# Dynamic convolution and SwiGLU, tile 0: the gain vector as one row turned by TensorE, weights in halves, the convolution in two row halves, x turned into all three slots without copies

### What is the reference?

```python
w = weight_gen - np.max(weight_gen, axis=-1, keepdims=True)
w = np.exp(w)
w = w / (np.sum(w, axis=-1, keepdims=True) + 1e-09)
x_pad = np.concatenate([np.zeros((B, K - 1, D)), x], axis=1)      # causal, K = 7
idx = np.arange(S)[:, None] + np.arange(K)[None, :]
x_unf = x_pad[:, idx, :].reshape(B, S, K, H, group)               # H = 8 heads of 24
x = np.einsum('bshk,bskhg->bshg', w, x_unf).reshape(B * S, D)

rms = np.sqrt(np.mean(x * x, axis=-1, keepdims=True) + 1e-06)
xn = x / rms * rms_g
g, val = xn @ w_gate, xn @ w_val
out = (g * (1.0 / (1.0 + np.exp(-g))) * val) @ w_out
```

### What does the change do?

`rms_g` comes as one row of 192 numbers instead of five loads of one number a partition; GpSimd doubles parts of the row and three matmuls turn it into the columns of `gains`. `w_gate` and `w_val` come in halves of 768 columns, the first halves early. The convolution of tile 0 is made for token rows 0 and 1, then 2 and 3, and squares, inverse root and scaling follow in the same halves, all scaling on ScalarE. The scaled x is written twice side by side, so that TensorE's turns put every half of x in the partitions where a slot wants it. `xr_a`, `xr_b` and `gain_row` lie in the part of `taps` whose load now waits until the turns are done. An Exp on one number brings ScalarE's table load forward. `w_lo` is made in three parts: 256, 512 and 768 columns. The second part of the first taps comes on ScalarE's queue, behind the first halves of the weights. There are 33 and 10 turns without use instead of 50 and 30.

```diff
-    g_d = rms_g.rearrange("(d a) -> d a", a=1)
+    g_d = rms_g.rearrange("(a d) -> a d", a=1)
...
+        tail = taps[:, FIRST * J * H:, :].rearrange("p q k -> p (q k)")
+        xr_a = tail[:, 0:2 * J * DA].rearrange("p (j d) -> p j d", j=J)
+        xr_b = tail[:, 2 * J * DA:2 * J * D].rearrange("p (j d) -> p j d", j=J)
+        gain_row = tail[0:1, 2 * J * D:2 * J * D + 5 * DB]
...
-        def rest_first(odd):
-
-            return out_ps[odd * DB:odd * DB + DB, 2:4, 0:N // 4].rearrange("p m (q c) -> p q m c", c=DB)
+        def first_slot_to(slot, part):
+
+            return xT[:, 0, slot, part, :].rearrange("p (j m c) -> p j m c", m=2, c=DB)
+
+        def first_slot_of(slot):
+
+            banks = (up_ps[:, 1, :, :], out_ps[:, 2:4, :], out_ps[:, 0:2, :])[slot]
+            return banks[:, :, 0:N // 2].rearrange("p m (j c) -> p j m c", c=DB)
...
-        WARM_TURNS, KEEP_TURNS = 50, 30
-        FIRST_DONE = NORM + K + 1
+        WARM_TURNS, KEEP_TURNS = 33, 10
+        FIRST_HALF = K + 1
+        FIRST_DONE = NORM + 2 * FIRST_HALF
+        W_LOW = (0, 2 * P, F // 2, F)
...
+        def load_first_taps(engine, n):
+
+            a, b = FIRSTS[n]
+            engine.dma_start(taps[:, a * J * H:b * J * H, :].rearrange("p q k -> p (q k)"),
+                             wg_d[:, a * J:b * J, :].rearrange("p t c -> p (t c)")).then_inc(first_loaded[n], 16)
...
-            load_w(0)
-            load_taps(1)
-            load_w(1)
-            load_w(2)
+            for s in range(SLOTS):
+                load_w(s, 0)
             load_first(1)
             sp.dma_start(raw_out, w_out_d).then_inc(wo_loaded, 16)
+            for s in range(SLOTS):
+                load_w(s, 1)
             for c in (2, 3):
                 sp.dma_start(x_buf[:, c % 2, :, :], x_d[:, J * c - PAD:J * c + J, :]).then_inc(x_loaded[c % 2], 16)
+            sp.wait_ge(xT_done, 1)
...
-            inverse_rms(0)
+            pool.wait_ge(gains_loaded, 16)
+            nc.gpsimd.tensor_copy(gain_row[:, 0:DB], gain_row[:, 2 * DB:3 * DB]).then_inc(gains_spread, 1)
+            nc.gpsimd.tensor_copy(gain_row[:, 4 * DB:5 * DB], gain_row[:, 3 * DB:4 * DB]).then_inc(gains_spread, 1)
+
+            for m, done in ((0, rms_first), (1, rms_done)):
+                js = slice(m * J // 2, (m + 1) * J // 2)
+                pool.wait_ge(squared, (m + 1) * J // 2)
+                nc.gpsimd.tensor_tensor(mean_sq[:, js], sq_mean[:, js], eps_rms[:, js], ALU.add).then_inc(mean_done, 1)
+                pool.wait_ge(mean_done, m + 1)
+                nc.gpsimd.tensor_tensor(inv_rms[:, js], mean_sq[:, js], minus_half[:, js], ALU.pow).then_inc(done, 1)
...
+            def load_val(s, n):
+                c, cols = CHUNKS[1][s], slice(n * F // 2, (n + 1) * F // 2)
+                act.dma_start(raw[DB:P, s, cols], w_val[c * DB:(c + 1) * DB, cols]).then_inc(w_loaded[n][s], 16)
+
+            for p0, p1 in halo_rows[B:B + 2]:
                 load_halo(act, p0, p1)
+            act.wait_ge(table_zeroed, 1)
+            nc.scalar.activation(spare[:, 0:1], spare[:, 0:1], ACT.Exp)
+            for p0, p1 in halo_rows[B + 2:]:
+                load_halo(act, p0, p1)
+            act.dma_start(gain_row[:, DB:4 * DB], g_d).then_inc(gains_loaded, 16)
+            load_val(0, 0)
             first_exps(0)
-
-            def load_val(s):
-                c = CHUNKS[1][s]
-                act.dma_start(raw[DB:P, s, :], w_val[c * DB:(c + 1) * DB, :]).then_inc(w_loaded[s], 16)
-
-            load_val(0)
-            act.dma_start(gains[:, 0:1], g_d[0:P, :]).then_inc(gains_loaded, 16)
-            for s in (1, 2):
-                for m in range(2):
-                    c = CHUNKS[m][s]
-                    act.dma_start(gains[m * DB:(m + 1) * DB, s:s + 1], g_d[c * DB:(c + 1) * DB, :]).then_inc(gains_loaded, 16)
-            load_val(1)
-            load_val(2)
+            load_val(1, 0)
+            load_val(2, 0)
+            load_first_taps(act, 1)
+            for s in range(SLOTS):
+                load_val(s, 1)
+
+            act.wait_ge(gains_turned, 1)
+            nc.scalar.activation(gains[:], up_ps[:, 0, 1, 0:SLOTS], ACT.Copy).then_inc(gains_done, 1)
...
+                act.wait_ge(gains_done, 1)
+                act.wait_ge(w_loaded[n][s], 32)
                 cols = slice(n * F // 2, (n + 1) * F // 2)
                 nc.scalar.activation(w_hi[:, s, cols], raw[:, s, cols], ACT.Copy, scale=gains[:, s:s + 1]).then_inc(w_hi_done, 1)
             w_high(0, 0)
+            w_high(0, 1)
...
+            def scale_first(js):
+                act.wait_ge(rms_first if js[0] < J // 2 else rms_done, 1)
+                for xr, d in ((xr_a, slice(0, DA)), (xr_b, slice(DA, D))):
+                    for j in js:
+                        src = first_y(j, d)
+                        nc.scalar.activation(xr[:, j, :].rearrange("p (o d) -> p o d", o=2),
+                                             src.unsqueeze(1).to_broadcast([P, 2, src.shape[-1]]), ACT.Copy,
+                                             scale=inv_rms[:, j:j + 1]).then_inc(xn_done, 1)
+
+            def x_high_first(slot):
+                if slot < SLOTS - 1:
+                    act.wait_ge(first_turned, slot + 1)
+                else:
+                    act.wait_ge(xT_done, 1)
+                nc.scalar.activation(first_slot_to(slot, 0), first_slot_of(slot), ACT.Copy).then_inc(x_hi_done, 1)
...
-            square(0, 0, range(J))
-            w_high(0, 1)
+            square(0, 0, range(J // 2))
             w_high(0, 2)
-            scale(0, 0, range(J // 2))
+            scale_first((0, 1))
+            square(0, 0, range(J // 2, J))
+            scale_first((2, 3))
+            for slot in range(SLOTS):
+                x_high_first(slot)
             first_exps(1)
-            x_high_moved(0, 0, 1)
...
+            def x_low_first(slot):
+
+                dve.wait_ge(x_hi_done, slot + 1)
+                nc.vector.tensor_tensor(first_slot_to(slot, 1), first_slot_of(slot), first_slot_to(slot, 0).bitcast(F32),
+                                        ALU.subtract).then_inc(x_lo_done, 1)
...
+                cols = slice(W_LOW[n], W_LOW[n + 1])
+                dve.wait_ge(w_hi_done, SLOTS * (n // 2) + s + 1)
...
-            for k in range(K):
-                if k + J > PAD:
-                    dve.wait_ge(xfirst_loaded[0], 16)
+            for m in range(2):
+                j0, j1 = m * J // 2, (m + 1) * J // 2
+                cols, q0, q1 = slice(j0 * D, j1 * D), j0 * H, j1 * H
                 heads = lambda a: a.rearrange("p (q g) -> p q g", g=G)
-                nc.vector.tensor_tensor(heads(first_prods[k]), heads(flat(x_first[:, k:k + J, :])),
-                                        tap_w[:, :, k].unsqueeze(2).to_broadcast([P, J * H, G]), ALU.mult).then_inc(first_mix, 1)
-            dve.wait_ge(first_mix, NORM + K)
-            nc.vector.tensor_tensor(first_prods[K - 2], first_prods[K - 2], first_prods[K - 1], ALU.add).then_inc(first_mix, 1)
+                for k in range(K):
+                    if k + j1 > PAD:
+                        dve.wait_ge(xfirst_loaded[0], 16)
+                    nc.vector.tensor_tensor(heads(first_prods[k][:, cols]), heads(flat(x_first[:, k + j0:k + j1, :])),
+                                            tap_w[:, q0:q1, k].unsqueeze(2).to_broadcast([P, q1 - q0, G]),
+                                            ALU.mult).then_inc(first_mix, 1)
+                dve.wait_ge(first_mix, NORM + m * FIRST_HALF + K)
+                nc.vector.tensor_tensor(first_prods[K - 2][:, cols], first_prods[K - 2][:, cols], first_prods[K - 1][:, cols],
+                                        ALU.add).then_inc(first_mix, 1)
             less_max(1)
-            w_low(0, 0)
-            scale_rest(0, 0)
-            w_low(0, 1)
-            w_low(0, 2)
-            x_low_moved(0, 0, 1)
+            for s in range(SLOTS):
+                w_low(0, s)
+            for slot in range(SLOTS):
+                x_low_first(slot)
+            for s in range(SLOTS):
+                w_low(1, s)
...
-                            w_low(1, f - 2)
+                            w_low(2, f - 2)
...
+            def turn_gains():
+
+                pe.wait_ge(gains_spread, 2)
+                for s, at in enumerate((DB, 0, 3 * DB)):
+                    mm = nc.tensor.matmul(up_ps[:, 0, 1, s:s + 1], gain_row[:, at:at + P], ident[0:1, 0:1],
+                                          start=True, stop=True)
+                mm.then_inc(gains_turned, 1)
+
+            def sum_first(m):
+
+                cols = slice(m * 2 * D, (m + 1) * 2 * D)
                 for k in range(K - 1):
-                    pe.wait_ge(first_mix, NORM + k + 1 if k < K - 2 else FIRST_DONE)
-                    for b in range(2):
-                        cols = slice(b * 2 * D, (b + 1) * 2 * D)
-                        mm = nc.tensor.matmul(out_ps[:, b, 0:2 * D], ident[:], first_prods[k][:, cols],
```

(134 more changed lines are left out.)

1 line of the change is left out of this document (removed).

### What did one profiled run look like?

One profiled execution on the slowest core, in us unless ns is written; L12 is line 12 of the kernel. 1 busy time (PEld: TensorE's weight loads), 2 busy tenths in 40 slices (PEclk: granted clock), 3 DMA queues, 4 the chain that ended last, 5 costly groups with the idle time before them and its releaser, 6 DMA issues.

```text
span 1261.3 us, 31948 instructions
## 1 busy us (share of the span) xinstructions
PE 1248.0 (99%) x13220; PEld 1189.6 (94%) x13220; DVE 1010.5 (80%) x1493; ACT 623.9 (49%) x1260; POOL 44.7 (4%) x75
## 2 busy tenths in 40 slices
PE   8999999999999999999999999999999999999998
PEld 6979999999999999999999999999999999999997
DVE  6989988887888888888877887878887878888643
ACT  4555554555446554445564445554445454454543
POOL 1000000000000000000000000000000000000000
PEclk8999999999999999999999999999999999999999
DMA  9101323333434233433233433334333334341220
GB/s 295 42 14 58 100 63 97 96 86 105 107 97 111 86 92 108 108 89 108 82 108 107 108 89 104 86 104 110 103 94 94 85 106 108 93 116 47 75 69 14
DMA packets 71140, 118.73 MB, mean 94 GB/s; under 512 B 7965, under 2 KB 51101, under 8 KB 70873
## 3 DMA queue, kind: packets, MB, share of 16 engines
q1 hardware_dynamic: 70172, 115.27, 33.4%
q10 hardware_dynamic: 828, 1.47, 0.5%
HBM read 80.53 MB, written 33.82 MB: 91 GB/s over the span
## 4 chain that ended last, share of the span: by engine, by line
PE 96%; DMA 1%; DVE 1%; ACT 1%; issue 0%; ACTq 0%; POOL 0%
PE up_ps L880 62%; PE out_ps L923 23%; PE out_ps L927 11%; DMA raw<-in_moe_w_val 1%; ACT xn L455 0%; DVE h_lo L787 0%; DMA taps<-in_weight_gen 0%; DVE h L756 0%; ACTq L411 0%; DVE last L706 0%; ACT silu L523 0%; ACT h_hi L541 0%; DVE prod L247 0%; ACT xn L443 0%; POOL inv_rms L375 0%
## 5 line engine op out<-in xcount | busy, mean ns | idle before, releaser
L880 PE MATMUL up_ps<-xT,w_hi 64*128 64x512 f32 x4608 | 781.8, 389 | 1.6 <-DVE h L756 0.8
L880 PEld LDWEIGHTS up_ps<-xT,w_hi 64*128 64x128 f32 x4608 | 490.4, 185 | 35.1 <-issue 3.0
L880 PE MATMUL up_ps<-xT,w_lo 64*128 64x512 f32 x2304 | 479.3, 388 | 0.0
L923 PE MATMUL out_ps<-wo,h_hi 64*128 64x384 f32 x3072 | 451.9, 353 | 2.0 <-DVE h_lo L787 1.1
L541 ACT ACTIVATE h_hi<-h 128x512 fp32r<-128x512 f32 x380 | 240.2, 632 | 400.4 <-DVE h L756 400.4
L927 PE MATMUL out_ps<-wo,h_lo 64*128 64x192 f32 x3072 | 422.7, 247 | 0.0
L756 DVE TENSOR_TENSOR h<-up_ps,silu 128x512 f32<-128x512 f32 x384 | 264.3, 688 | 185.6 <-ACT silu L523 183.5
L927 PEld LDWEIGHTS out_ps<-wo,h_lo 64*128 64x128 f32 x3072 | 330.7, 187 | 2.7
L923 PEld LDWEIGHTS out_ps<-wo,h_hi 64*128 64x128 f32 x3072 | 325.7, 184 | 5.7 <-DVE last L706 1.6
L523 ACT ACTIVATE silu<-up_ps 128x512 f32<-128x512 f32 x384 | 226.9, 591 | 178.9 <-PE up_ps L880 175.2
L787 DVE TENSOR_TENSOR h_lo<-h,h_hi 128x512 fp32r<-128x512 f32 x384 | 262.3, 683 | 23.4 <-ACT h_hi L541 22.7
(11 more groups left out here) (80 smaller groups left out, 272.8 us busy)
## 6 DMA issues: line engine op xcount, KB each, us to landing
xT<-x_turned SPq DMA_DIRECT2D x162, 256.0 KB, 4.9
x_buf<-in_x SPq DMA_DIRECT2D x30, 960.0 KB, 4.8
x_turned<-raw SPq DMA_DIRECT2D x216, 96.0 KB, 2.0
result<-last SPq DMA_DIRECT2D x32, 384.0 KB, 2.3
taps<-in_weight_gen SPq DMA_DIRECT2D x1, 3136.0 KB, 20.6
xT<-xT SPq DMA_DIRECT2D x9, 256.0 KB, 3.8
raw<-in_moe_w_gate SPq DMA_DIRECT2D x3, 384.0 KB, 8.7
raw<-in_moe_w_val ACTq DMA_DIRECT2D x3, 384.0 KB, 10.7
```

The costliest lines, as they stand in the source:

```text
L880: mm = nc.tensor.matmul(ps[:, banks, :], w[rows, s, cols], xT[rows, t, s, part, :], start=(at == 0), stop=ends)
L923: nc.tensor.matmul(out_ps[:, j, 0:2 * D], h_hi[rows, g % HB, cols], wo[rows, g, :, :].rearrange("p a d -> p (a d)"), start=(g == 0 and k < ...
```

### How long did it take before?

| | before |
|---|---|
| median of 3 runs | 1263.75 us (1263.31 to 1264.8) |
| the profiled execution: its own time, its span | 1263.09 us, 1261.3 us |
| PE (TensorE) busy | 1248.0 us, 99% |
| DVE (VectorE) busy | 1010.5 us, 80% |
| ACT (ScalarE) busy | 623.9 us, 49% |
| POOL (GpSimd) busy | 44.7 us, 4% |
| granted TensorE clock, 20 to 25, 25 to 30, 30 to 35 us | 0.78, 0.54, 1.00 |
| TensorE busy, 20 to 25 and 60 to 80 us | 1.33 of 5, 17.53 of 20 us |

### What was expected?

TensorE was taken as the steady-state bound; first matmul near 20.4 us, 4.4 earlier, and first h 4.1 us earlier were summed to 4.2 us off 1263.75, predicting 1259.5 us, range 1256.8 to 1262.4.

### What happened to the run time?

The edit hardly moved the run time (-0.44%).

The changed kernel takes 1259.07 us (median of 6 runs, 1258.53 to 1259.4) against 1263.53 us for the kernel before (6 runs, 1262.81 to 1267.24): 4.46 us less, ratio 0.9956 with a 95% interval of 0.9945 to 0.9967.

A forecast was written before the change was run, and what follows sets the result against it.

The forecast's parts named there:

- What bounds it: Whole kernel: TensorE is the bound in steady state, so the change is worth the time taken off before the first matmul.
- hands the gain on: VectorE, after the first matmul: must start the first h earlier too; forecast 4.1 us earlier.
- The forecast sum: Whole kernel: 4.2 us less, from 1263.75 us.
- its two events: Start of TensorE's and VectorE's main work: first matmul 4.4 us earlier, near 20.4; first h 4.1 us earlier, near 25.7.
- The gain vector: Before the squares: five small loads landing at 17.5 us kept the squares behind the first w_hi until 18.39 us.
- The sums in halves: Convolution of tile 0 on TensorE: sums start near 8.5 us, first half ends near 12.4, second near 16.3.
- one step missed: Ahead of the squares of tile 0: squares and weights no longer queue ahead; no separate size given.
- two terms behind them: After the second half of the sums: two squares 0.6 us, the inverse root 1.4 us.
- Hand-on to the first h: VectorE: w_lo of 1.9 us now precedes tap norm and first h; x residues end near 22.3, h starts near 25.7.
- The clock: TensorE, 25 to 30 us: a clock kept high, 0.54 before, gives little more, since the third block waits for h.
- The other side: Start: late halos and gain row idle TensorE, clock halves, VectorE stalls it; ends at 1264.5 us; slower, chance 0.04.
- Its price: The slower way: sums at 1.3 us each and TensorE stalled again at the first blocks lose about 5 us more.

### Why was the prediction right?

The prediction was 4.2 us less, 1259.5; measured were 4.46 us less, 1259.07. The main cause is that VectorE starts the first h (silu times value) at 25.35 us instead of 29.77, 4.42 us earlier, and from that instruction to the last addition of the output the two kernels take the same 1227.6 to 1227.7 us. VectorE's queue behind the first h is what carries this on: it ends with the convolution of the second tile 29.6 to 29.7 us later in both kernels, and TensorE then waits for that tile, 0.53 us before and 0.72 after. Adding an instruction of 2.1 us to VectorE's queue ahead of the first h, with TensorE's start left to itself, made the kernel 2.9 us slower (1261.96), while TensorE waited for that h.

Point by point:

- **What bounds it.** The prediction said that the change is worth what it takes off the start, if VectorE hands the gain on. That held. TensorE is busy 99% of the span in both kernels; past tile 0 and its hand-over nothing differs. The forecast sum, 4.2 us, lies between its two events, 4.4 at the first matmul and 4.1 at the first h, without saying which counts. The two profiled executions cannot tell (4.58 and 4.42 at the events, 4.57 at the last addition); other kernels do. With all of the early `w_lo` made ahead of the residues of x, the first matmul came 1.24 us later than in the changed kernel, the first h 0.40 earlier, and the last addition 0.27 earlier.
- **The gain vector.** It said that five small loads landing at 17.5 us held the squares. As one row the gains are there at 6.3 us. Put back as five loads in the changed kernel, they landed at 13.7 us and the kernel took 1262.52 us, 3.45 more. Part of that is not the gains but the five issues on ScalarE's queue: they put off the first exp by 1.93 us, and with a later issue a half of `w_val` landed 3.6 us later, ahead of the squares. The five loads, of 128 and four times 64 numbers one by one, took 9.6 to 10.2 us each in the kernel before and 6.1 to 7.9 put back; one row of 768 bytes took 3.6 us (2.71 to 6.31). The Trainium skill, DMA: Bandwidth & Descriptors, section "Why small descriptors are slow (HBM only)", says that each packet carries a fixed overhead and each DMA operation a fixed amount of descriptor data, so that small ones are slow. The trace agrees in direction only: the row is also issued earlier and ahead of the load of `w_val`, and no run parts the two.
- **The sums in halves.** It put the end of the second half at 16.3 us and the squares right behind. The sums started at 7.92 (8.5 forecast) and ended at 15.93. Here one step missed: squares and weights were said to queue no longer. They still do. The squares of rows 0 and 1 started at 12.40 us, behind a `w_hi` that had waited for its half of `w_val` until 11.55, and those of rows 2 and 3 at 16.26, behind the scaling of the first two rows, not at 15.93. The earlier sums and this queue nearly cancelled, and so did two terms behind them (the squares of rows 2 and 3 took 0.83 us for 0.6, the inverse root 1.09 for 1.4); that the first matmul came at 20.23 us (20.4 forecast) is luck to this extent. With the convolution whole again the kernel took 1262.39 us, 3.32 more: without halves ScalarE idles 3.98 us.
- **The two parts do not add.** Each of the two, taken back alone, costs 3.3 to 3.45 us of a total of 4.46. The squares need both the gains and the sums. So all the rest of the change, without the gain row or without the halves, is worth 0.56 and 0.69 us against the kernel before on the same chip (1263.08), and the first of these is not clear of noise. The gain row alone, the sums in halves alone, the weights in halves and the turns of x without copies were not tried one by one.
- **Where 4.58 us at the first matmul come from**, by the two timelines: the inverse root ends 2.93 us earlier (21.11 to 18.18); the scaling starts 0.91 sooner behind it, since no `w_hi` waits for the third chunk; scaling is 0.33 longer, as ScalarE does all of it; and the high copy starts 1.07 sooner behind it, since most turns of x are done beside the scaling.
- **Hand-on to the first h.** Forecast 25.7, measured 25.35. Conversion of x without copies between partitions saves another 0.94 us (3.46 to 2.52 from the first high copy to the last residue). Against it, three `w_lo` of 512 columns, 1.99 us (1.9 forecast), now stand ahead of the tap norm and the first h. TensorE's wait ahead of its third block, 1.49 us, is their mark.
- **The clock.** The prediction said that a clock kept up gives little more, since TensorE waits for the first h anyway. Before, the granted clock was 0.54 from 25 to 30 us, after 2.9 us of idle and 0.8 more; after, it stayed at 1.00. By the trace of the kernel before, the slow first block made the silu hold the first h 0.8 us beyond the end of VectorE's own tap norm (28.97 to 29.77); that is the most that the clock can have in the 4.42. In the changed kernel a lower clock in these two blocks costs nothing at the first h: with the five gain loads put back it was 0.50 from 24 to 27 us, and from the first matmul to the first h it took 5.13 us, against 5.12 at 1.00. Taking out all ten turns behind the sums left the clock at 1.00 and the time at 1258.94; in the profiled execution with more turns in the kernel before the clock fell all the same. Where the clock fell behind the first h, in the kernel with the added instruction, it cost 2.1 us in full.
- **The other side.** The way to a slower kernel was late inputs, an idle TensorE, a lower clock in the sums and a longer queue of VectorE that stalls TensorE. The first three did not come: TensorE idled 0.20 us behind its 33 warm turns, and the granted clock was 1.00 to 50 us. The stall did, 1.49 us. Its price was too small by its own terms: twelve sums at 1.3 instead of 0.645 us are 7.9 us more, not 5.

What stays open: making all of the early `w_lo` ahead of the residues of x should have given 1.5 us, and gave nothing (1259.05). In its trace TensorE's wait for the first h was gone, but the `w_hi` ahead of the squares was 0.58 us later, and GpSimd took 0.66 us longer, 0.54 of it in the second inverse root; the first h came just 0.40 earlier. Why all its runs stayed level isn't shown.

### What carries over to other kernels?

When the start of a kernel is shortened and the long rest is bound by TensorE, look for the event that the rest runs from, and check it over several traces: the right one keeps a constant distance to the end (1227.6 to 1227.7 us here), the wrong one does not. Traces in which both events move together cannot tell; one is needed that moves them apart. Then look for the queue that explains the distance: here VectorE's, full for 29.6 us behind the first h, up to the second tile. Two waits that end at nearly the same time must be removed together; taking back either of them costs most of the gain (3.3 to 3.45 of 4.46 us). An idle TensorE hides behind another engine's queue, and so does a lower clock: with 0.50 from 24 to 27 us, the first h kept its distance from the first matmul to 0.01 us.

### What did the runs show of the hardware?

- Idle time alone did not tell whether the clock falls. It stayed at 1.00 after 2.67 us of idle (changed kernel, no turns behind the sums) and after 2.33 and 1.36 us with 1.7 us of work between them (changed kernel, convolution of tile 0 in one piece). It fell to 0.50 at 24 us after idle times of 1.49 and 1.62 us with 1.7 us of work between them (changed kernel, gains in five loads), while TensorE was busy again. It was 0.54 over 5 us after 2.88 us and another 0.79 (the kernel before, where it had fallen within the first of them: 0.88 from 22 to 23 us), 0.50 after 2.58 and 0.78 (the same with 52 turns), and 0.55 after 3.53 us (one more instruction on VectorE). The two levels in 1 us windows are 0.50 and 1.00, that is 1.2 and 2.4 GHz. The Trainium skill, TensorE: Matmul & The Clock Gate, section "Part 1: The HAM clock gate", says that activity releases the throttle and that the moment of the release varies from run to run; the trace agrees on the two levels, and no two traces of one kernel here show the variation.
- The inverse root on GpSimd (two columns) took 0.71 us with VectorE idle (convolution of tile 0 in one piece), 0.83 and 1.04 us beside VectorE in the changed kernel, and 1.37 us beside three `w_lo` of 768 columns; the profile's spans on GpSimd are rough.
